# Recurrence: keys and state on the other partition half, key products alternating with solve, level and delta products in four quarters of the array

## The diff under test

Keys and queries are laid out with the two heads of a pair on exchanged partition halves, and the state with them. The gram, query, predict and state products so use the array's rows of one half and its columns of the other, while the solve, level and delta products stay as they were. TensorE's order is changed: gram products alternate head by head with solve products, state products with level-16 left and with delta products, query products with level-16 right and with delta products. From chunk 3 on, the first halves of gram and query use bank 0 and the second halves bank 1 (before: gram bank 0, query bank 1). The transposes for the gates move ahead of solve, on ScalarE their copies ahead of the gram scaling. The level functions are also rewritten by means of one function per head; only those that the new groups call are shown.

```diff
@@ -372,6 +373,12 @@
         o_mm = sem("o_mm")
         acc_ok = sem("acc_ok")
 
+
+        def gram_bank(n, p):
+            return bank[3] if n == 0 and p == 1 else bank[0] if n < 3 else bank[p]
+
+        def query_bank(n, p):
+            return bank[1] if n < 3 else bank[p]
 
         def turned_tile(n):
             return QT * (n // QT) + n % QT // 2 + BT * (n % 2)
@@ -801,63 +808,100 @@
             def key_rows(n):
                 return D if n == 0 else CH
 
-            def gram_bank(n, p):
-                return bank[3] if n == 0 and p == 1 else bank[0]
+            def keys(n, a, which, h):
+                return kq_sb[half_rows(CH - a, key_rows(n)), n % NKQ, which, h]
+
+            def gram_ready(n, p):
+                pe.wait_ge(k_in[n % NKQ], loads_of(n))
+                if n >= 3:
+                    pe.wait_ge(r_ok, 2 * n)
+                    pe.wait_ge(pt_ok, 2 * n - 1 + p)
+                elif n:
+                    pe.wait_ge(r_ok, 2 * n + p)
+
+            def gram_head(n, h):
+                for a in HALVES:
+                    k = keys(n, a, 0, h)
+                    last = mul(gram_bank(n, h // NH)[half_rows(a), CH * (h % NH):CH * (h % NH) + CH], k, k)
+                return last
 
             def gram_product(n, p):
-                pe.wait_ge(k_in[n % NKQ], loads_of(n))
-                if n:
-                    pe.wait_ge(r_ok, 2 * n + p)
+                gram_ready(n, p)
                 for h in heads(p):
-                    for a in HALVES:
-                        k = kq_sb[half_rows(a, key_rows(n)), n % NKQ, 0, h]
-                        last = mul(gram_bank(n, p)[half_rows(a), CH * (h % NH):CH * (h % NH) + CH], k, k)
+                    last = gram_head(n, h)
                 last.then_inc(r_mm, 1)
 
+            def query_ready(n, p):
+                pe.wait_ge(q_in[n % NKQ], loads_of(n))
+                if n >= 3:
+                    pe.wait_ge(r_ok, 2 * n + p + 1)
+                elif n or p:
+                    pe.wait_ge(pt_ok, 2 * n + p)
+
+            def query_head(n, h):
+                for a in HALVES:
+                    last = mul(query_bank(n, h // NH)[half_rows(a), CH * (h % NH):CH * (h % NH) + CH], keys(n, a, 0, h), keys(n, a, 1, h))
+                return last
+
             def query_product(n, p):
-                pe.wait_ge(q_in[n % NKQ], loads_of(n))
-                if n or p:
-                    pe.wait_ge(pt_ok, 2 * n + p)
+                query_ready(n, p)
                 for h in heads(p):
-                    for a in HALVES:
-                        kq_h = kq_sb[half_rows(a, key_rows(n)), n % NKQ, :, h]
-                        last = mul(bank[1][half_rows(a), CH * (h % NH):CH * (h % NH) + CH], kq_h[:, 0], kq_h[:, 1])
+                    last = query_head(n, h)
                 last.then_inc(p_mm, 1)
 
 
             def level_out(a, g):
                 return bank[2][half_rows(a), CH * g:CH * g + CH]
 
+            def left16_ready(n):
                 pe.wait_ge(r16_ok, n + 1)
                 pe.wait_ge(x16_ok, n + 1)
                 if n >= 1:
                     pe.wait_ge(y32_ok, n)
...
+            def left16_heads(g):
+                for a in HALVES:
+                    last = mul(level_out(a, g), R16[half_rows(a), g], X16[half_rows(a), g])
+                return last
+
+            def right16_heads(n, g):
+                for a in HALVES:
+                    last = mul(level_out(a, g), Z16[half_rows(a), g], solved16(Y[half_rows(a), n % NY], g))
+                return last
...
@@ -874,10 +918,19 @@
                 pe.wait_ge(s_ok, 2 * c + p - 1)
                 for h in heads(p):
                     for a in HALVES:
-                        last = mul(small(3 + p, a, h), kq_sb[half_rows(a), c % NKQ, 0, h], columns(state[:, c % 2], a, h))
+                        last = mul(small(3 + p, a, h), keys(c, a, 0, h), columns(state[:, c % 2], CH - a, h))
                 last.then_inc(e_mm, 1)
 
-            def solve(c, p):
+            def solve_head(c, h):
+                for a in HALVES:
+                    e = columns(vt_sb[:, 0] if c == 0 else err, a, h)
+                    last = mul(small(3 + h // NH, a, h), Y[half_rows(a), c % NY, h], e)
+                return last
+
+            def solve_with_gram(c, p):
+                ahead = c + 3 < NC
+                if ahead:
+                    gram_ready(c + 3, p)
                 pe.wait_ge(y32_ok, c + 1)
                 if c == 0:
                     pe.wait_ge(vt_ok, 2)
@@ -885,32 +938,98 @@
                 else:
                     pe.wait_ge(e_ok, 2 * c + p - 1)
                 for h in heads(p):
-                    for a in HALVES:
-                        e = columns(vt_sb[:, 0] if c == 0 else err, a, h)
-                        last = mul(small(3 + p, a, h), Y[half_rows(a), c % NY, h], e)
-                last.then_inc(f_mm, 1)
+                    if ahead:
+                        g = gram_head(c + 3, h)
+                    v = solve_head(c, h)
+                if ahead:
+                    g.then_inc(r_mm, 1)
+                v.then_inc(f_mm, 1)
 
             def advance(c, p):
                 pe.wait_ge(delta_ok, 2 * c + p + 1)
                 for h in heads(p):
                     for a in HALVES:
-                        last = mul(small(3 + p, a, h), kt_sb[half_rows(a), c % NKT, D * h:D * h + CH], columns(delta, a, h))
+                        last = mul(small(3 + p, CH - a, h), kt_sb[half_rows(a), c % NKT, D * h:D * h + CH], columns(delta, a, h))
                 last.then_inc(s_mm, 1)
 
-            def read_out(c, p):
+            def state_head(c, h):
+                for a in HALVES:
+                    last = pe.matmul(small(5 + h // NH, a, h), keys(c, a, 1, h), columns(state[:, c % 2], CH - a, h),
+                                     start=(h % NH == 0), stop=False, skip_group_check=True)
+                return last
+
+            def delta_head(c, h):
+                for a in HALVES:
+                    last = pe.matmul(small(5 + h // NH, a, h), PT[half_rows(a), c % NPT, h], columns(delta, a, h),
+                                     start=(c == 0), stop=True, skip_group_check=True)
+                return last
+
+            def delta_ready(c, p):
                 pe.wait_ge(pt_ok, 2 * c + p + 1)
                 pe.wait_ge(delta_ok, 2 * c + p + 1)
                 if c >= 1:
-                    pe.wait_ge(xt_ok, 2 * c + p - 1)
-                for h in heads(p):
+                    pe.wait_ge(state_read, 2 * c + p - 1)
+
+            def state_with_left16(c):
+                onward = c + 1 < NC
+                if onward:
+                    left16_ready(c + 1)
+                if c >= 1:
+                    pe.wait_ge(xt_ok, 2 * c - 1)
+                for i in range(NH):
                     if c >= 1:
-                        for a in HALVES:
-                            pe.matmul(small(5 + p, a, h), kq_sb[half_rows(a), c % NKQ, 1, h],
-                                      columns(state[:, c % 2], a, h), start=True, stop=False)
-                    for a in HALVES:
-                        last = pe.matmul(small(5 + p, a, h), PT[half_rows(a), c % NPT, h], columns(delta, a, h),
-                                         start=(c == 0), stop=True)
-                last.then_inc(read_mm, 1)
+                        r = state_head(c, i)
+                    if onward:
+                        z = left16_heads(i)
+                if c >= 1:
+                    r.then_inc(state_read, 1)
+                if onward:
+                    z.then_inc(z16_mm, 1)
+
+            LAG = 3
+
+            def state_with_delta(c):
+                if c >= 1:
+                    pe.wait_ge(xt_ok, 2 * c)
+                    for i in range(LAG):
+                        state_head(c, NH + i)
+                delta_ready(c, 0)
+                for i in range(NH):
+                    if c >= 1 and LAG + i < NH:
+                        r = state_head(c, NH + LAG + i)
+                    x = delta_head(c, i)
+                if c >= 1:
+                    r.then_inc(state_read, 1)
+                x.then_inc(read_mm, 1)
+
+            def query_with_right16(c):
+                ahead, onward = c + 3 < NC, c + 1 < NC
+                if ahead:
+                    query_ready(c + 3, 0)
+                if onward:
+                    pe.wait_ge(z16_ok, c + 2)
+                for i in range(NH):
+                    if ahead:
+                        q = query_head(c + 3, i)
+                    if onward:
+                        y = right16_heads(c + 1, i)
+                if ahead:
+                    q.then_inc(p_mm, 1)
+                if onward:
+                    y.then_inc(y16_mm, 1)
+
+            def query_with_delta(c):
+                ahead = c + 3 < NC
+                if ahead:
+                    query_ready(c + 3, 1)
+                delta_ready(c, 1)
+                for i in range(NH):
```

(68 more changed lines are left out.)

## The program it belongs to

```python
def _attn_ref(q, k, v, beta):
    k_n = k / (np.linalg.norm(k, axis=-1, keepdims=True) + 1e-06)
    state = np.zeros((B, H, D, D))                      # B, H, S, D = 4, 8, 768, 48
    for t in range(S):
        kt, vt, bt = k_n[:, :, t], v[:, :, t], beta[:, :, t, None]
        y[:, :, t] = np.einsum('bhd,bhde->bhe', q[:, :, t], state)
        v_old = np.einsum('bhde,bhd->bhe', state, kt)
        state = state + bt[:, :, :, None] * np.einsum('bhd,bhe->bhde', kt, vt - v_old)
    return y

def reference(**kwargs):
    x = attn_out.transpose(0, 2, 1, 3).reshape(B * S, H * D)
    x = _moe_ref(x=x, **moe_kwargs)       # top 1 of 8 experts, 384 -> 1024 -> 384, ReLU
    return _moe2_ref(x=x, **moe2_kwargs)  # all 4 experts, weighted by normalized shares
```

## Where the time went without the edit

| what | value |
|---|---|
| median of three runs | 1404.21 us |
| span of the profiled execution | 1404.9 us |
| TensorE busy over the span | 1344.5 us (96%) |
| VectorE busy over the span | 1017.4 us (72%) |
| from 160 to 185 us: TensorE, VectorE, ScalarE busy | 23.84, 20.06, 19.15 of 25 us |
| from 160 to 185 us: granted TensorE clock, DMA share | 1.00, 0.55 |

### Profiler output for the unedited kernel

The page is one execution under the profiler, slowest core; times in us unless marked ns, Lnnn a source line. Parts: engine busy times, 40 slices in busy tenths (PEclk is TensorE's granted clock), DMA queues, the critical chain, the costliest instruction groups (busy, mean ns, idle before and its releaser), DMA issues.

```text
span 1404.9 us, 34313 instructions
## 1 busy us (share of the span) xinstructions
PE 1344.5 (96%) x12765; PEld 1234.7 (88%) x12766; DVE 1017.4 (72%) x1936; ACT 368.6 (26%) x883; POOL 379.0 (27%) x460
## 2 busy tenths in 40 slices
PE   7889899889999999999999999999999999999996
PEld 7779788888899899987999999999999999999996
DVE  5678787656656666678877777777777777777775
ACT  3557677530111111122121111111121111211110
POOL 1001011115444440575122221213131313131325
PEclk8999999989999999999999999999999999999998
DMA  6655454445333321100000000000000000000003
GB/s 156 134 113 135 107 139 109 121 138 183 111 121 107 108 74 63 41 12 12 23 12 22 11 22 11 23 11 22 11 22 11 22 11 22 11 22 12 11 18 117
DMA packets 101968, 85.55 MB, mean 61 GB/s; under 512 B 57521, under 2 KB 93489, under 8 KB 101873
## 3 DMA queue, kind: packets, MB, share of 16 engines
q1 hardware_dynamic: 78336, 44.62, 12.7%
q10 hardware_dynamic: 20464, 29.89, 6.7%
q0 software_dynamic: 3072, 9.71, 1.9%
HBM read 68.01 MB, written 16.18 MB: 60 GB/s over the span
## 4 chain that ended last, share of the span: by engine, by line
PE 88%; DVE 4%; issue 3%; ACT 2%; POOL 1%; DMA 1%; SPq 0%; ACTq 0%; POOLq 0%; DVEq 0%
PE bank L1022 23%; PE bank L1024 23%; PE bank L1023 23%; PE bank L785 12%; PE bank L1058 2%; PE bank L908 1%; PE bank L911 1%; ACT R L1229 1%; POOL out_dram L779 1%; PE bank L1029 1%; PE bank L919 1%; DVE sums L1909 1%; DVE x_mixed L1896 0%; DMA kt_sb<-in_kt_dram 0%; ACTq L1237 0%
## 5 line engine op out<-in xcount | busy, mean ns | idle before, releaser
L1924 DVE SCALAR_TENSOR_TENSOR y_all<-bank,aux_all,y_all 128x384 f32<-128x384 f32 x360 | 218.0, 616 | 102.4 <-PE bank L1024 100.1
L1464 ACT ACTIVATE gTh<-sums 128x512 fp32r<-128x512 f32 x192 | 110.9, 624 | 614.3 <-PE bank L1024 610.5
L1909 DVE TENSOR_TENSOR sums<-bank,sums 128x512 f32<-128x512 f32 x336 | 223.7, 688 | 59.2 <-PE bank L1024 45.8
L1022 PE MATMUL bank<-v2h,gTh 128*128 128x384 f32 x768 | 257.2, 335 | 1.4 <-DVE y_all L1924 0.7
L1024 PE MATMUL bank<-v2h,gTl 128*128 128x384 f32 x768 | 257.2, 335 | 0.0
L1023 PE MATMUL bank<-v2l,gTh 128*128 128x384 f32 x768 | 256.9, 334 | 0.0
L662 POOL TENSOR_TENSOR w_split_sb<-w_raw,w_split_sb 128x384 fp32r<-128x384 f32 (+1 forms) x98 | 110.3, 1170 | 156.4 <-ACT w_split_sb L1418 142.3
L1022 PEld LDWEIGHTS bank<-v2h,gTh 128*128 128x128 f32 x768 | 144.2, 188 | 3.9 <-DVE y_all L1924 1.0
L1023 PEld LDWEIGHTS bank<-v2l,gTh 128*128 128x128 f32 x768 | 144.2, 188 | 1.8
L1024 PEld LDWEIGHTS bank<-v2h,gTl 128*128 128x128 f32 x768 | 144.1, 188 | 0.0
L1913 DVE SCALAR_TENSOR_TENSOR gTl<-sums,gTh 128x512 fp32r<-128x512 f32 x192 | 139.4, 767 | 4.9 <-ACT gTh L1464 1.6
(11 more groups left out here) (239 smaller groups left out, 2668.0 us busy)
## 6 DMA issues: line engine op xcount, KB each, us to landing
w_raw<-in_moe_w_dram ACTq DMA_DIRECT2D x13, 1536.0 KB, 6.9
xs_in<-x_rows SPq DMA_DIRECT2D x31, 203.0 KB, 2.4
v_raw<-in_moe_w_dram SPq DMA_DIRECT2D x15, 384.0 KB, 3.1
kq_sb<-in_kq_dram SPq DMA_DIRECT2D x28, 192.0 KB, 3.7
vt_sb<-in_vt_dram ACTq DMA_DIRECT2D x20, 192.0 KB
vA_raw<-in_moe_w_dram SPq DMA_DIRECT2D x15, 256.0 KB, 2.6
kq_sb<-in_kq_dram SPq DMA_DIRECT2D x14, 256.0 KB, 6.0
x_rows<-zeros SPq DMA_DIRECT2D x15, 203.0 KB, 4.0
```

The source lines that it names most:

```text
L1022: pe.matmul(dst, lh, rh, start=first, stop=False)
L1464: act.activation(sum_place(gTh, k), sums[:, SUM_TILE[k]], ACT.Relu).then_inc(g_hi, 1)
L1909: dve.tensor_tensor(out_, x, y, ALU.add).then_inc(sum_ok, 1)
L1924: dve.scalar_tensor_tensor(out=a, in0=src, scalar=share, in1=a, op0=ALU.mult, op1=ALU.add).then_inc(acc_ok, 1)
```

## Measured

The edit cost 1.5% of the run time.

The changed kernel takes 1424.41 us in the median of 4 runs (1423.03 to 1426.87) against 1403.43 us of the kernel before (4 runs, 1400.11 to 1405.25). The ratio is 1.0152, 95% interval 1.0126 to 1.0177: slower by 1.5%.

The account below looks back on a forecast made before the run. The prediction took the recurrence's loop through VectorE, SyncE and the block loads as the bound, with TensorE about as tight. Adding 11 us over eight chunks, less about 3 us in the last three, it forecast 1412 us, between 1388 and 1432.

Parts of the forecast that it names:

- the late mask: In the recurrence, VectorE's mask of the first query product starts near 175.5 instead of 173.72, 1.8 us later per chunk.
- TensorE saves time in four quarters: In the recurrence's small products: instructions some 18 ns apart instead of about 30, saving about 4 us of TensorE per chunk.
- The way over the loads of the inverse blocks limits the chunk: Recurrence loop over VectorE, SyncE and block loads, 21.36 us, becomes 23.1 us: 1.4 us over the estimated mean, eight chunks.
- the 0.4 us allowed for: Per chunk of the recurrence: mask 1.8 us later, but chunk only 1.4 us longer, 23.1 against an estimated mean of 21.7.
- The last three chunks: End of the recurrence, no query product: shorter TensorE work gives back about 3 us.
- The strongest way to the other side: Recurrence: block loads land 1 to 2 us earlier, chunks shrink some 2 us, kernel 1388 us; faster by over 0.5%: 0.22.

## Review

### Why the prediction was right in direction and too small in size

Main cause. The change makes the kernel slower because the first query product, now third in TensorE's order behind two interleaved groups and the gate product, holds up VectorE, which masks it in the middle of a stretch in which it has no slack: the mask starts 5.69 us behind VectorE's transpose of the loaded inverse blocks, the start of its chunk, in place of 3.41 us. Moving that one mask behind the join of the blocks, VectorE's second transpose, with TensorE's order as changed, gives 1405.36 us, the time of the kernel before (1404.87 us measured alongside). Moving only the query product back in the kernel before, behind the first read-out, costs 15.9 us (1417.67 against 1401.76 us).

The forecast was 8 us more: 1.4 us in each of eight chunks for the late mask, less 3 us at the end. The medians differ by 21.0 us, the profiled spans by 16.3 us. Its steps, one by one:

- A later mask is the new cost on VectorE's way: right. It was put at 1.8 us per chunk; it measured 2.28 us. The order alone gives about 1.7 to 2.0 us (5.08 to 5.40 us in three chunks, against the mean of 3.41 us). In three others the mask came at 5.90 to 6.37 us, with a stop of TensorE of 0.76 to 0.91 us ahead of it in which the profile shows no wait. The forecast had no such term. A stretch of independent products in four quarters stopped in the same way, for 1.1 to 2.05 us after each 128, in one case 256, matmul instructions.
- TensorE saves time in four quarters, and this becomes a longer wait of TensorE: right in kind. Its busy time fell by 21 us. With the same order in two quarters the kernel took 1458.03 us. The forecast gave this wait no price, and this is the step that failed. TensorE stands still for up to 4.3 us ahead of level 32, the last level of the inverse, comes back at a granted clock of 0.50, and runs level 32 and predict at the lower level; that lies on VectorE's way with 0.80 and 0.56 us per chunk, 1.36 us together. Twelve products of ones, whose result nobody uses, in front of level 32 took these two stretches back to 4.93 and 0.88 us, and the kernel to 1419.49 us, 13.4 us above the kernel before. Part of the gain was lost again, since the mask came at 6.41 us in place of 5.69 us. Moving the query product back in the kernel before, which leaves the clock from 100 to 250 us at 0.97, made the mask 1.88 us later but the chunk only 1.31 us longer, close to the 1.4 us forecast.
- The way over the loads of the inverse blocks limits the chunk, and the late mask lengthens it, by 1.4 us: wrong. The new costs, 3.64 us per chunk together, outgrew its slack. The loads were no longer waited for, 1.32 us came back, and 2.32 us per chunk are left. Against the forecast that is 0.48 us more for the mask, 1.36 us for the clock and 0.92 us less for what came back beyond the 0.4 us allowed for, 0.92 us in sum.
- The last three chunks, which have no query product, give back 3 us: too much. What follows the seven chunks, up to the last ranks, takes 49.5 us (270.46 to 319.94) against 50.5 us (253.62 to 304.10), 1 us.
- The strongest way to the other side, chunks that follow a faster TensorE if the loads land earlier, to 1388 us: no run shows it. With the loads split over two queues the changed kernel takes 1402.96 us with the query product early, and 1401.99 us with the mask behind the join, both the same as before within the interval. In the kernel before, splitting the loads removed VectorE's 11.0 us of waits for them and won nothing; but there the split made ScalarE late with the scaled gram matrix, for which TensorE then waited 7.9 us.

Of the 21.0 us between the medians, 4.7 us are not in the two profiled spans: the profile before is of an execution some 3.3 us above its median, the profile after of one 1.4 us below.

The direction came out by the way that was forecast, the late mask. What stays open is why these relieved versions do not go clearly below the kernel before. The clock of 0.89 and the stops of TensorE are there in the trace, but no run took them away.

### What to carry to other kernels

Reordering an engine that has time to spare can lengthen a loop that runs over another engine: for each product that is moved back, look who takes its result and what stands behind that in its program order. Moving the consumer back too costs one line. When an engine becomes faster inside a chain that it does not limit, count its waits as a price as well: TensorE came back from waits of 1.9 to 4.3 us at half clock, and the two stretches behind them, which were on the path, took 1.36 us longer per chunk. Before work is moved to an engine with time to spare, see what stands behind it there: four loads issued first thing by ScalarE made its next result late, and TensorE waited 7.9 us for it.

### What the runs showed of the hardware

- A long stretch of small products with nothing to wait for did not keep up the pace of its bursts. In four quarters at a granted clock of 1.00 it ran at 10 ns per matmul instruction between gaps of 1.1 to 2.05 us, one gap per 256 instructions (128 weight loads, 128 matmuls) in most cases; start to start 3.45 to 4.00 us per 128, as slow as two quarters without gaps (27.6 ns each, 3.5 us per 128). Four quarters helped in a burst and not in a long stretch. That the supply of instructions is the limit is the reading of it.
- Four quarters on four different products do overlap: in the changed recurrence 15 ns per instruction (solve with gram: eight in 0.12 us at 170.52 to 170.64) against 29 ns for products of this kind in two quarters in the kernel before (32 query instructions from 172.40 to 173.33 us).
- The granted clock was 0.50 in the stretches right behind TensorE's waits for the second transpose, of 1.93 to 4.30 us, in all seven chunks of the changed kernel (161.75 to 168.58 us behind one of 3.00, 185.65 to 192.47 us behind one of 4.16), and it was 1.00 again behind them, with TensorE busy.
